# q and k laid out with the head dimension as rows before the launch; zero matmuls at the start; chunk copies ahead of g's rounding

## The diff under test

- The host lays q and k out as (pair, 2 x head dimension, sequence), in the order of keys that the turns gave. Each is loaded with one transfer of 128 rows of 3,072 bytes.
- The turns of q and k (TensorE) and their copies out of PSUM (ScalarE, in pair 0 also VectorE) are gone. ScalarE now scales q of pair p+2 in place, 768 columns in one instruction, in tile step 8.
- Loads of pair p+2 wait until GpSimd has split pair p+1, as they now write the tiles that it reads.
- Pair 0 has tiles of its own; its bit products take q unscaled, and ScalarE rounds straight from the loaded tiles.
- TensorE multiplies zeros by zeros in pair 0: eleven matmuls at the start, three after the bit products, five after the patterns.
- In the first MLP layer ScalarE copies a finished chunk out of the accumulators (act_x2) before it rounds g (act_g_hi).

```diff
@@ -18,8 +18,8 @@
-AUX_USES = 9
-AUX_ACT = 6
+AUX_USES = 5
+AUX_ACT = 2
 AUX_DVE = 3
...
@@ -65,7 +66,7 @@
...
         "pe": ["pt", "pv", "scores0", "scores1", "aux"],
-        "act": ["pt_hi", "exp0", "exp1", "aux_act", "out_act", "sum"],
+        "act": ["pt_hi", "exp0", "exp1", "aux_act", "out_act", "sum", "scaled"],
         "dve": ["rowmin", "recip", "aux_dve", "pt_lo", "out_dve"],
...
@@ -112,8 +113,8 @@
...
         st_hot = [sb(stage, n, [P, S], F32R) for n in ("q_hot", "k_hot")]
-        nat = [sb(stage, n, [P, T, 2, D], F32) for n in ("q_nat", "k_nat")]
-        turned = [sb(stage, n, [P, S], F32) for n in ("q_t", "k_t")]
+        first_qk = [sb(stage, n, [P, S], F32) for n in ("q_first", "k_first")]
+        loaded = [sb(stage, n, [P, S], F32) for n in ("q_t", "k_t")]
         stage.close()
...
@@ -168,6 +169,10 @@
...
+        first_q = x_norm
+        zeros = E[:, RING - 1, 0:HALF // 2].bitcast(BF16)
         att.close()
@@ -201,26 +205,23 @@
-        FIRST_PAIR = {"aux": AUX_USES, "aux_act": AUX_ACT, "aux_dve": AUX_DVE, "hi": 2, "lo": 2}
+        FIRST_PAIR = {"aux": AUX_USES, "aux_act": AUX_ACT, "aux_dve": AUX_DVE, "hi": 2, "lo": 2, "scaled": 1}
...
-        def aux_turn(b, x, h):
-            return BIAS + b * AUX_USES + 2 * x + h + 1
         def aux_dot(b):
-            return BIAS + b * AUX_USES + 4 + 1
+            return BIAS + b * AUX_USES + 1
         def aux_hot(b, x, h):
-            return BIAS + b * AUX_USES + 5 + 2 * h + x + 1
-        def act_turn(b, x, h):
-            return BIAS + b * AUX_ACT + 2 * x + h + 1
+            return BIAS + b * AUX_USES + 1 + 2 * h + x + 1
         def act_hot(b, h):
-            return BIAS + b * AUX_ACT + 4 + h + 1
+            return BIAS + b * AUX_ACT + h + 1
+        def scaled(b):
+            return BIAS + b + 1
...
@@ -267,25 +268,15 @@
...
-        def pe_turn(eng, b, x, h):
-            if x or h:
-                eng.wait_ge(sems["aux_act"], act_turn(b, x, h) - 1)
-            elif not is_zero(b):
-                eng.wait_ge(sems["aux_act"], act_hot(b - 1, 1))
-            if h == 0:
-                eng.wait_ge(loads["qk"[x]], 32 * (b + 1))
-            for c in range(T // 2):
-                mm = eng.transpose(aux_ps[:, c * P:(c + 1) * P],
-                                   nat[x][:, h * (T // 2) + c, :, :], ident[:, :])
-            mm.then_inc(sems["aux"], 1)
         def pe_dots(eng, b):
-            eng.wait_ge(sems["aux_act"], act_turn(b, 1, 1))
+            eng.wait_ge(sems["aux_act"], act_hot(b - 1, 1))
+            eng.wait_ge(sems["scaled"], scaled(b))
+            eng.wait_ge(loads["k"], 16 * b)
             for x in range(2):
...
                     mm = eng.matmul(aux_ps[o:o + KB, 0:HALF], proj_bd[:, x, :],
-                                    turned[x][:, h * HALF:(h + 1) * HALF], start=True, stop=True)
+                                    loaded[x][:, h * HALF:(h + 1) * HALF], start=True, stop=True)
             mm.then_inc(sems["aux"], 1)
...
@@ -298,30 +289,31 @@
...
+        def pe_busy(eng, n):
+            for _ in range(n):
+                eng.matmul(slot[1][:, 1, 0:HALF], zeros[:, 0:P], zeros, start=True, stop=True)
         def pe_first(eng):
-            eng.wait_ge(loads["ident"], 16)
+            eng.wait_ge(loads["t_zeros"], 1)
+            pe_busy(eng, 11)
+            eng.wait_ge(loads["proj"], 64)
             for x in range(2):
-                eng.wait_ge(loads["qk"[x]], 32)
-                for h in range(2):
-                    for c in range(G):
-                        mm = eng.transpose(first_bank[x][h][:, c * P:(c + 1) * P],
-                                           nat[x][:, h * G + c, :, :], ident[:, :])
-                    mm.then_inc(loads["t_turn"], 1)
-            eng.wait_ge(loads["coef"], 1)
-            for x in range(2):
-                eng.wait_ge(loads[("t_q", "t_k")[x]], 2)
+                eng.wait_ge(loads[("t_first_q", "t_first_k")[x]], 16)
                 for h in range(2):
                     o = (2 * x + h) * KB
-                    mm = eng.matmul(slot[0][o:o + KB, 0, 0:HALF], proj_bd[:, x, :],
-                                    turned[x][:, h * HALF:(h + 1) * HALF], start=True, stop=True)
+                    mm = eng.matmul(slot[0][o:o + KB, 0, 0:HALF], proj_bd[:, 1, :],
+                                    first_qk[x][:, h * HALF:(h + 1) * HALF], start=True, stop=True)
             mm.then_inc(loads["t_dots"], 1)
+            pe_busy(eng, 3)
             eng.wait_ge(loads["consts"], 32)
...
                                start=True, stop=True).then_inc(loads["t_hot"], 1)
+            pe_busy(eng, 5)
             eng.wait_ge(loads["t_hi_q"], 2)
...
@@ -333,6 +325,7 @@
...
             pe_scores(eng, 0, 2)
+            eng.wait_ge(loads["ident"], 16)
...
@@ -356,22 +349,16 @@
         def pe_att(eng, p, first=False, prepare=True, turn=True, last=False):
...
                 pe_tile(eng, p, n)
-                if first and n < 2:
-                    pe_turn(eng, 1, n, 0)
                 if first and n == 2:
...
                     pe_hot(eng, p + 1, *HOT_STEPS[n - first])
-                if turn and 7 <= n < 11:
-                    pe_turn(eng, p + 2, (n - 7) // 2, (n - 7) % 2)
                 if first and n + AHEAD == T:
...
                     pe_scores(eng, p, n + AHEAD)
-                if first and n < 2:
-                    pe_turn(eng, 1, n, 1)
                 if n >= G:
...
@@ -411,29 +398,22 @@
-        def act_turned(eng, b, x, h):
-            eng.wait_ge(sems["aux"], aux_turn(b, x, h))
-            eng.wait_ge(sems["lo"], BIAS + 2 * b + x - 1)
-            eng.activation(turned[x][:, h * HALF:(h + 1) * HALF], aux_ps[:, 0:HALF], ACT.Copy,
-                           scale=-1.0 / float(D) ** 0.5 if x == 0 else 1.0
-                           ).then_inc(sems["aux_act"], 1)
+        def act_scale(eng, b):
+            eng.wait_ge(loads["q"], 16 * b)
+            eng.activation(loaded[0][:, :], loaded[0][:, :], ACT.Copy, scale=-1.0 / float(D) ** 0.5
+                           ).then_inc(sems["scaled"], 1)
         def act_first(eng):
             hs = [slice(0, HALF), slice(HALF, S)]
-            for h in range(2):
-                eng.wait_ge(loads["t_turn"], h + 1)
-                eng.activation(turned[0][:, hs[h]], first_bank[0][h][:, 0:HALF], ACT.Copy,
-                               scale=-1.0 / float(D) ** 0.5).then_inc(loads["t_q"], 1)
-            eng.wait_ge(loads["proj"], 64)
-            eng.activation(proj_bd[:, 0, :], proj_bd[:, 0, :], ACT.Copy, scale=-1.0
-                           ).then_inc(loads["coef"], 1)
-            eng.wait_ge(loads["t_q"], 2)
-            eng.activation(opA[0][0][0:D, :], turned[0][0:D, :], ACT.Copy
-                           ).then_inc(loads["t_hi_q"], 1)
-            eng.activation(opB[0][0][D:2 * D, :], turned[0][0:D, :], ACT.Copy
-                           ).then_inc(loads["t_hi_q"], 1)
-            eng.wait_ge(loads["t_k"], 2)
-            eng.activation(opA[0][1][0:D, :], turned[1][0:D, :], ACT.Copy
+            eng.wait_ge(loads["t_first_q"], 16)
+            eng.activation(opA[0][0][0:D, :], first_qk[0][0:D, :], ACT.Copy,
+                           scale=-1.0 / float(D) ** 0.5).then_inc(loads["t_hi_q"], 1)
+            eng.activation(first_q[:, :], first_qk[0][:, :], ACT.Copy,
+                           scale=-1.0 / float(D) ** 0.5).then_inc(loads["t_q"], 1)
+            eng.activation(opB[0][0][D:2 * D, :], first_qk[0][0:D, :], ACT.Copy,
+                           scale=-1.0 / float(D) ** 0.5).then_inc(loads["t_hi_q"], 1)
+            eng.wait_ge(loads["t_first_k"], 16)
+            eng.activation(opA[0][1][0:D, :], first_qk[1][0:D, :], ACT.Copy
                            ).then_inc(loads["t_hi_k"], 1)
...
@@ -446,6 +426,9 @@
...
                 act_exp(eng, 0, m)
+            eng.wait_ge(loads["t_dots"], 1)
+            eng.activation(proj_bd[:, 0, :], proj_bd[:, 0, :], ACT.Copy, scale=-1.0
+                           ).then_inc(loads["coef"], 1)
             eng.wait_ge(loads["coefs"], 32)
...
@@ -539,17 +522,14 @@
...
                                    ACT.Copy).then_inc(sems["pt_hi"], 1)
-                if first and n < 2:
-                    eng.wait_ge(loads["t_op1"], 3 * n + 3)
-                    act_turned(eng, 1, n, 0)
-                if turn and 7 <= n < 11:
-                    act_turned(eng, p + 2, (n - 7) // 2, (n - 7) % 2)
+                if first and n == 0:
+                    act_scale(eng, 1)
+                if turn and n == 8:
+                    act_scale(eng, p + 2)
                 if n + AHEAD - 1 < TILES or not last:
...
                     act_sum(eng, p, n // T)
-                if first and n < 2:
-                    act_turned(eng, 1, n, 1)
                 if prepare and HOT_STEPS.get(n - first, (0, 0))[0] == 1:
...
@@ -565,12 +545,8 @@
         def dve_first(eng):
             hs = [slice(0, HALF), slice(HALF, S)]
-            for h in range(2):
```

(66 more changed lines are left out.)

## What the kernel has to compute

```python
# batch 2, heads 8, sequence 768, head dimension 64; d_model 512, d_ff 2048
q_bucket = sum_k((q @ proj > 0) * 2**k);  k_bucket = the same of k      # 6 bits
scores = where(q_bucket[:, None] == k_bucket[None, :], q @ k.T / sqrt(D), -1e9)
attn = exp(scores - max) / (sum(exp) + 1e-9)
x = (attn @ v), heads side by side                                      # 1536 x 512
h = x @ w_in1;  g = (a0 + a1 h + a2 h^2 + a3 h^3) / (1 + |b0||h| + |b1| h^2 + 1e-6)
x2 = g @ w_out1
h = x2 @ w_in2;  out = (h - tanh(h)) @ w_out2
```

## Where the time went without the edit

| | |
|---|---|
| median of 3 runs (lowest to highest) | 758.51 us (756.13 to 758.93) |
| the profiled execution: its time, its span | 758.12 us, 756.2 us |
| busy share of the span: PE, PEld, DVE, ACT, POOL | 98%, 84%, 80%, 65%, 36% |
| chain that ended last, by engine | PE 83%, DVE 12%, issue 2%, ACT 1% |
| from 150 to 200 us (attention loop): ACT busy, DVE busy | 44.39 of 50 us, 43.72 of 50 us |
| granted clock of TensorE, 15 to 25 us; 25 to 300 us | 0.69; 1.00 |
| TensorE's waits for the chunk copies (x_raw, L1067) | 0.7 us in all, one wait |
| from one pair's bit products to the next's (VectorE, 107.18 to 135.08 us) | 27.90 us |

### One profiled run, no edit

How to read it: one execution, slowest core, us unless ns; L and a number is a source line. 1 busy time by engine, 2 the same in 40 slices (tenths; PEclk the granted TensorE clock), 3 DMA queues, 4 the chain that set the end, 5 groups by cost and what they waited for, 6 DMA issues and landing times.

```text
span 756.2 us, 12132 instructions
## 1 busy us (share of the span) xinstructions
PE 742.6 (98%) x3792; PEld 635.3 (84%) x3792; DVE 606.6 (80%) x932; ACT 489.7 (65%) x960; POOL 272.8 (36%) x249
## 2 busy tenths in 40 slices
PE   5999999999999999999999999999999999999998
PEld 3999999999998888787888888888888788888886
DVE  4888988888997999999988888975696598885622
ACT  4889889889897787778767776764554233332321
POOL 5775574574579100000000000000048499993000
PEclk8999999999999999999999999999999999999999
DMA  7569779779564600000000033230000110000101
GB/s 197 122 167 212 171 175 206 167 176 209 134 166 133 208 1 1 0 1 1 0 1 15 28 84 112 84 112 15 0 1 29 42 43 29 14 15 1 55 1 55
DMA packets 66396, 60.21 MB, mean 80 GB/s; under 512 B 31920, under 2 KB 50608, under 8 KB 66352
## 3 DMA queue, kind: packets, MB, share of 16 engines
q1 hardware_dynamic: 64640, 59.19, 30.9%
q10 hardware_dynamic: 1712, 0.46, 0.3%
HBM read 31.66 MB, written 3.19 MB: 46 GB/s over the span
## 4 chain that ended last, share of the span: by engine, by line
PE 83%; DVE 12%; issue 2%; ACT 1%; ACTq 0%; DVEq 0%
PE acc L886 29%; PE h_ps L852 16%; PE h_ps L976 9%; PE slot L265 9%; PE turn_ps L391 8%; PE pv_ps L349 4%; PE pv_ps L351 4%; DVE pol L1195 2%; DVE sqr L1174 2%; DVE pol L1206 1%; DVE pol L1181 1%; DVE pol L1187 1%; PE aux_ps L278 1%; DVE sqr L1198 1%; DVE g_lo L1219 1%
## 5 line engine op out<-in xcount | busy, mean ns | idle before, releaser
L799 POOL TENSOR_TENSOR wout_raw<-win_hi 128x256 f32<-128x256 f32 x8 | 8.9, 1134 | 320.6 <-DVE win_lo L1227 310.2
L632 DVE TENSOR_TENSOR pt_lo<-turn_ps,pt_hi 128x384 fp32r<-128x384 f32 x192 | 97.8, 550 | 20.7 <-ACT pt_hi L539 19.8
L852 PE MATMUL h_ps<-x_hi,win_lo 128*128 128x512 f32 x256 | 99.9, 390 | 0.0
L852 PE MATMUL h_ps<-x_lo,win_hi 128*128 128x512 f32 x256 | 99.6, 389 | 0.0
L852 PE MATMUL h_ps<-x_hi,win_hi 128*128 128x512 f32 x256 | 99.6, 389 | 0.0
L539 ACT ACTIVATE pt_hi<-turn_ps 128x384 fp32r<-128x384 f32 x192 | 84.9, 492 | 21.4 <-PE turn_ps L391 20.8
L1015 ACT ACTIVATE g_hi<-pol 128x512 fp32r<-128x512 f32 x80 | 50.7, 634 | 67.7 <-PE acc L886 33.1
L590 DVE TENSOR_REDUCE row_min<-slot 128x1 f32<-128x768 f32 x96 | 90.7, 945 | 3.2 <-PE slot L265 2.8
L471 ACT ACTIVATE E<-slot,row_min 128x768 f32<-128x768 f32 x96 | 87.4, 911 | 1.9 <-issue 1.3
L1219 DVE TENSOR_TENSOR g_lo<-pol,g_hi 128x512 fp32r<-128x512 f32 x80 | 65.7, 821 | 20.2 <-ACT g_hi L1015 19.8
L391 PE MATMUL turn_ps<-ident,E 128*128 128x128 f32 x576 | 80.7, 275 | 0.0
(11 more groups left out here) (202 smaller groups left out, 1844.3 us busy)
## 6 DMA issues: line engine op xcount, KB each, us to landing
win_raw<-in_moe_w_in SPq DMA_DIRECT2D x32, 256.0 KB, 3.3
wout_raw<-in_moe_w_out SPq DMA_DIRECT2D x32, 256.0 KB, 3.1
q_nat<-in_q SPq DMA_DIRECT2D x16, 192.0 KB, 3.4
v_nat<-in_v SPq DMA_DIRECT2D x8, 384.0 KB, 3.4
k_nat<-in_k SPq DMA_DIRECT2D x14, 192.0 KB, 3.6
qA<-q_hi SPq DMA_DIRECT2D x14, 192.0 KB, 2.6
qB<-q_hi SPq DMA_DIRECT2D x14, 192.0 KB, 3.0
qB<-q_lo SPq DMA_DIRECT2D x14, 192.0 KB, 3.2
```

The source lines that it names most:

```text
L632: eng.tensor_tensor(pt_lo[dst], turn_ps[h][:, 0:HALF].rearrange("r (k n) -> r k n", n=P), pt_hi[dst].bitcast(F32), ALU.subtract).then_inc( ...
L852: mm = eng.matmul(h_ps[t % 4][:, :], w[:, ws], columns(x, kt, c), start=kt + n == 0, stop=kt == KT - 1 and n == 2)
```

## A guess before measuring

TensorE was taken as the attention loop's limit, ScalarE second. Gains 9.5 + 2 (turns) - 1.5 (scaling) + 2.5 (start) + 1 (clock) = 13.5 us, from 758.5 to 745 us, range 740.5 to 750.5.

## Timing with the edit

Faster: a run takes 0.79% less time than it did.

| | before | after |
|---|---|---|
| median of 5 runs (lowest to highest) | 757.88 us (756.13 to 758.93) | 751.52 us (750.94 to 753.79) |
| ratio to before, 95% interval | | 0.9921 (0.9903 to 0.9940) |
| span of the profiled execution | 756.2 us | 749.4 us |

The account below looks back on a forecast made before the run.

Parts of the forecast that it names:

- The failed step: Attention loop: four turns of q or k fewer per pair, 0.35 to 0.47 us each, about 9.5 us for six pairs.
- the transfers were taken to be off the path: Loads by DMA: the same bytes in longer pieces, off the path; no gain or loss counted.
- 8 us less: Attention loop: 9.5 us gained from six pairs' turns, less 1.5 us for ScalarE's scaling.
- The size of a turn: TensorE in the attention loop: 0.35 to 0.47 us each; a tile takes 2.04 us plain, 2.51 us with a turn.
- The single scaling of 768 columns: ScalarE in the attention loop: estimated at 0.85 us in one tile step; costs 0.2 us per pair, 1.5 us in all.
- The start: Start of the kernel: without turns, products need only q, k and proj, so first scores come about 2.5 us earlier.
- 2 for the turns of pair 1: Pair 0, where pair 1's turns were made, the first taking 0.85 us at the low clock: about 2 us gained.
- 1 for the clock: Zero matmuls: if they raise the clock, stretches that ran at 1.2 GHz gain about 1 us more.
- The earlier chunk copies: First MLP: can remove one 0.7 us TensorE wait, push rounding of g back some 2.4 us; counted as 0.
- The rival that the prediction had named: ScalarE and operand chain become the limit, eating the turns' gain; late rounding stalls VectorE in the MLP; 761 us, no separate chance.

## Review

### Why the prediction was wrong

**The main cause.** The forecast was 745 us, from 13.5 us of gain; the kernel took 751.5 us. The failed step was that removing the turns of q and k from TensorE would shorten each pair of the attention loop by nearly their whole length, because TensorE ran without waits there before and the transfers were taken to be off the path. Right behind TensorE lay a chain of other engines: GpSimd splits q, adds x_pair and splits k, SyncE's queue issues ten transfers in order, and the scores of the next pair's first tile, made in tile step 9, need the last of them, the key patterns. Before, that transfer landed only 1.3 us (pair 1) to 2.1 us ahead of its use. The change took three turns of 0.35 us out of the stretch of TensorE ahead of that matmul. At the same time it put the load of k, which now waits for GpSimd's split, into the chain: from the end of that split to the issue of the key patterns the queue took 8.5 to 9.0 us in pairs 1 to 5, against 7.6 to 7.7 us before. GpSimd in turn waits for a pair's last patterns before it splits the next q, so the chain runs in rounds, and a round took 27.5 to 28.0 us. After the change TensorE waited for such transfers four times, up to 2.9 us, and from the first bits to the last the loop took 0.7 us more than before, where 8 us less were forecast. That this chain holds the loop is shown by one edit: moving GpSimd's addition of 1.8 us behind the split of k, with all work kept and nothing of TensorE's changed, took the kernel from 751.5 to 747.4 us, and a pair from up to 28.1 (the first from 30.9) to 27.1 us. What share of the loss is the load's is not shown: with the load issued behind the first head's patterns the kernel took 752.0 us, but there it only slowed the second head's copies in the same round. No kernel was run with the load of k outside the chain.

**Why pair 1 lost most.** The faster start moved TensorE ahead by 7 us, but the chain by only 3.5 us (the key patterns of pair 2 were issued at 60.95 instead of 64.47 us): GpSimd's split of k ended 4.9 us earlier, and 1.4 us of that were lost in the longer stretch of the queue. So TensorE stood still for 2.7 us there, and then ran slow: in the window behind the wait the granted clock is 0.57, in the ones on either side 1.00. Windows of the kernel after (us, then busy us of PE, PEld, DVE, ACT and POOL with counts, then granted clock, DMA share, GB/s):

```profile
50.00:60.00 10.00, 10.00 (x69) 9.53 (x68) 9.04 (x17) 9.34 (x23) 3.33 (x4) 1.00 0.67 178
63.00:67.00 4.00, 3.06 (x10) 2.96 (x11) 0.96 (x1) 0.05 (x1) 3.34 (x3) 0.57 0.99 263
67.00:75.00 8.00, 8.00 (x58) 6.87 (x57) 6.53 (x12) 7.28 (x17) 6.03 (x6) 1.00 0.71 171
```

Pair 1 took 30.9 us, 3.0 us more than before. Pairs 2 to 4 took only 0.5 to 0.8 us less each, and pair 5 took 0.2 us more. In the kernel without the zero matmuls, 1.35 us later at the first bits, TensorE waited 1.2 us there, pair 1 took 28.1 us, and the last bits came no later.

**The size of a turn.** It was put at 0.35 to 0.47 us, or 1.6 us for four, the upper figure from one step of 2.51 us, the first of the four. Counted by the starts of the weight loads, all four steps took 2.40 us before, and 2.05 us is a plain step, so 1.4 us is their price. With the addition moved and the scaling left out, 1.1 us of it were gained for each pair.

**ScalarE.** The single scaling of 768 columns was taken to cost 0.2 us for each pair; it costs 0.3 us once the chain is out of the way (27.1 us for a pair with it, 26.8 us without). That step was right in kind and nearly in size. Named as a rival for the missing gain, it fails: with the scaling alone left out the kernel took 752.4 us. Its traces show 0.85 us for one, as estimated.

**The start.** 5.5 us were forecast up to the point where pair 0 makes pair 1's bits (2.5 for the start, 2 for the turns of pair 1, 1 for the clock); 6.7 us were measured. Without the zeros the first bits came 1.35 us later, by one execution of each kernel; among all kernels with zeros their place varied by 1.3 us, so the zeros' part is 0.4 to 1.7 us. The 5.5 us held, and were somewhat low.

**The MLP.** The earlier chunk copies were counted as 0, as a wait of 0.7 us removed against a later rounding of g. They gained 0.9 us. VectorE's quadratic of two neighbouring tiles, before and after (first the kernel before, then the one after); the step shrinks from 6.13 to 5.22 us, while from 250.23 to 339.89 us before and from 244.44 to 334.10 us after the tiles ahead of it take the same 89.66 us:

```profile
339.89 0.74 DVE L1174 SCALAR_TENSOR_TENSOR sqr<-sqr,cb_abs,mag 128x512 f32<-128x512 f32 x1
346.02 0.74 DVE L1174 SCALAR_TENSOR_TENSOR sqr<-sqr,cb_abs,mag 128x512 f32<-128x512 f32 x1
```

```profile
334.10 0.74 DVE L1155 SCALAR_TENSOR_TENSOR sqr<-sqr,cb_abs,mag 128x512 f32<-128x512 f32 x1
339.32 0.74 DVE L1155 SCALAR_TENSOR_TENSOR sqr<-sqr,cb_abs,mag 128x512 f32<-128x512 f32 x1
```

That the reordering did it is read from the place of the gain and from the wait for x_raw, which is gone after; it wasn't tried alone.

**The sum as measured:** 6.7 (start) - 0.7 (loop) + 0.9 (MLP) = 6.9 us, beside 6.8 us between the two spans. The rival that the prediction had named, with ScalarE and the operand chain as the new limit, was half right in its mechanism: the chain ate the loop's gain, ordered loads included, while ScalarE alone held nothing up and the start and the MLP kept their gains. It had been given 761 us, 9.5 us more than measured.

**What would have shown it.** The timeline of the kernel before had the issue of the key patterns (kA<-k_hot) of pair 1 at 64.47 us, 3.4 us to land, and the matmul that needs them at 69.20 us. A slack of 1.3 us, and 1.9 to 2.1 us in the pairs behind it, stands against 1.05 us of turns ahead of that matmul and whatever the load of k adds to the queue by its new wait. That is a warning; the list of waits can't show it, because TensorE didn't wait yet. The Trainium skill, in DMA: Bandwidth & Descriptors, section "Anatomy of one DMA — SWDGE (gpsimd) path", says that any wait on a semaphore happens on the issuing sequencer and not in the DMA engines; it describes transfers issued by GpSimd. This case's trace agrees for SyncE's: the queue's load of k at 52.11 us came only after GpSimd's k_lo, which ended at 51.95 us, and all copies and patterns behind it followed one by one up to 60.95 us.

### What to carry to other kernels

Before work is taken from the engine that limits a loop, look up, for each operand that other engines deliver to it, when it lands and when it is used, and how long the delivering chain needs for one round by itself: the loop gets no faster than that. Ask also whether the change puts anything new into that chain; here a load that had been issued early now waited for another engine at the head of an ordered queue, and the stretch behind it grew by 0.9 to 1.4 us. Where the slack is small, shorten the delivering chain with the same change; here a 1.8 us addition that no transfer of the chain needed stood in its middle, and moving it was worth 4 us. A gain at the start reached the end only as far as the chain that feeds the loop started earlier too: here TensorE came 7 us earlier, the chain 3.5. And a median over transfers of two kinds can hide that one kind got faster and the other slower; look at each by itself.

### What the runs showed of the hardware that was not expected

In the run without zero matmuls the profile gives a granted clock of 1.00 from 5 to 10 us, yet the bit products of that stretch take 0.85 us, against 0.52 us behind the zeros; in the kernel before, the same figure stood beside three transposes of 0.87 us, against 0.49 us later on. The windows of the run without zeros:

```profile
5.00:10.00 5.00, 2.95 (x12) 0.64 (x12) 2.47 (x5) 3.34 (x6) 4.36 (x3) 1.00 0.75 243
```

So in these first microseconds the duration of a matmul tells the rate and the column doesn't. The zeros did not bring the fast rate each time, either: in the six kernels that have them, one execution each, the first bit products took 0.52, 0.52, 0.55, 0.66, 0.85 and 0.85 us, each time beside a granted clock of 1.00. The Trainium skill, in TensorE: Matmul & The Clock Gate, section "Seeing it yourself", warns that the clock's events in a profile can be unreliable and should be checked against other evidence; by these durations that holds here.

How long a copy of 192 KB took to land depended on what stood right ahead of it in the queue. In pairs 1 to 5 the first head's copy of qA landed in 2.5 to 2.7 us when the queue had issued no load in the microsecond before it (in the kernel before, and with the load of k moved back), and in 3.4 to 3.9 us right behind the load of k of 384 KB (in the kernel after). With the load of k moved back, the second head's landed in 4.5 to 5.1 us right behind two such loads, those of k and v.
